# Attention and two MLPs on one core: Vector turns a tile's finished result one step earlier

**Trace summary.** How to read it: one execution, slowest core, us unless ns; L and a number is a source line. 1 busy time by engine, 2 the same in 40 slices (tenths; PEclk the granted TensorE clock), 3 DMA queues, 4 the chain that set the end, 5 groups by cost and what they waited for, 6 DMA issues and landing times.

```text
span 1299.9 us, 18037 instructions
## 1 busy us (share of the span) xinstructions
PE 1284.9 (99%) x5893; PEld 1075.1 (83%) x5893; DVE 1221.6 (94%) x1173; ACT 1142.0 (88%) x1315; POOL 416.2 (32%) x193
## 2 busy tenths in 40 slices
PE   8899999999999999999999999999999999999998
PEld 7788888888888888888888888888888888888876
DVE  6798999999999999999999999999999999999898
ACT  3787998989989989899899898998988989988997
POOL 1534514315135143251350532514505325132000
PEclk9999999999999999999999999999999999999999
DMA  9111130220220302203112022031120220210001
GB/s 338 21 17 33 25 66 19 47 58 9 65 48 17 65 15 49 57 8 65 45 20 65 12 52 57 8 65 41 24 63 10 56 57 1 58 38 20 9 9 17
DMA packets 117733, 56.67 MB, mean 44 GB/s; under 512 B 102848, under 2 KB 104000, under 8 KB 117440
## 3 DMA queue, kind: packets, MB, share of 16 engines
q1 hardware_dynamic: 116640, 56.07, 18.6%
q10 hardware_dynamic: 1056, 0.13, 0.1%
HBM read 16.84 MB, written 6.29 MB: 18 GB/s over the span
## 4 chain that ended last, share of the span: by engine, by line
PE 93%; DVE 5%; ACT 1%; DMA 1%; issue 0%; SPq 0%; ACTq 0%
PE ps L937 38%; PE ps L905 38%; PE ps L786 7%; PE ps L799 7%; DVE gate L669 1%; DVE g_lo L675 1%; PE ps L840 1%; DVE negmax L577 1%; DMA kv_sb<-in_kv 1%; DVE gate L664 0%; PE ps L848 0%; DVE probs L590 0%; ACT gate L479 0%; PE ps L856 0%; PE ps L828 0%
## 5 line engine op out<-in xcount | busy, mean ns | idle before, releaser
L675 DVE TENSOR_TENSOR g_lo<-gate,g_hi 128x1024 fp32r<-128x1024 f32 x384 | 544.5, 1418 | 1.2 <-ACT g_hi L493 1.2
L669 DVE SCALAR_TENSOR_TENSOR gate<-gate,ps 128x1024 f32<-128x1024 f32 x384 | 463.5, 1207 | 9.5 <-ACT gate L487 9.2
L493 ACT ACTIVATE g_hi<-gate 128x1024 fp32r<-128x1024 f32 x384 | 402.7, 1049 | 2.9 <-DVE gate L669 2.7
L361 POOL TENSOR_TENSOR pt_lo<-pt,pt_hi 128x1024 fp32r<-128x1024 f32 x63 | 151.8, 2410 | 612.1 <-ACT pt_hi L435 612.1
L937 PE MATMUL ps<-g_hi,w_hi 128*128 128x512 f32 x768 | 301.1, 392 | 0.9 <-DVE out_sb L682 0.8
L937 PE MATMUL ps<-g_hi,w_lo 128*128 128x512 f32 x768 | 299.5, 390 | 0.0
L937 PE MATMUL ps<-g_lo,w_hi 128*128 128x512 f32 x768 | 296.5, 390 | 0.6 <-DVE g_lo L675 0.6
L356 POOL TENSOR_TENSOR probs<-probs,rinv 128x768 f32<-128x768 f32 x91 | 216.6, 2389 | 109.5 <-DVE rinv L586 109.4
L479 ACT ACTIVATE gate<-ps 128x1024 f32<-128x1024 f32 x192 | 197.1, 1026 | 55.9 <-PE ps L905 55.8
L477 ACT ACTIVATE gate<-ps 128x1024 f32<-128x1024 f32 x192 | 196.2, 1022 | 52.5 <-PE ps L905 51.3
L487 ACT ACTIVATE gate<-gate 128x1024 f32<-128x1024 f32 x187 | 198.6, 1062 | 6.0
(11 more groups left out here) (76 smaller groups left out, 1421.5 us busy)
## 6 DMA issues: line engine op xcount, KB each, us to landing
pt<-turned_p SPq DMA_DIRECT2D x336, 96.0 KB, 2.2
out<-out_sb SPq DMA_DIRECT2D x94, 64.0 KB, 1.8
kv_sb<-in_kv SPq DMA_DIRECT2D x11, 512.0 KB, 8.2
q_in<-in_q SPq DMA_DIRECT2D x88, 64.0 KB, 2.2
w_raw<-in_moe_w_in SPq DMA_DIRECT2D x2, 1024.0 KB, 15.1
kv_sb<-in_kv SPq DMA_DIRECT2D x2, 256.0 KB, 12.4
out_sb<-in_q SPq DMA_DIRECT2D x1, 256.0 KB, 12.9
q_in<-in_q SPq DMA_DIRECT2D x1, 256.0 KB, 12.6
```

The lines of the kernel that those rows point to most:

```text
L361: nc.gpsimd.tensor_tensor(piece(pt_lo, g), piece(pt, g), piece(pt_hi, g).bitcast(F32), ALU.subtract).then_inc(pt_lo_done, 1)
L493: nc.scalar.activation(g_hi[:, n % RING, :], gate[:, n % RING, :], ACT.Copy).then_inc(g_hi_done, 1)
L669: nc.vector.scalar_tensor_tensor(out=gate[:, n % RING, :], in0=gate[:, n % RING, :], scalar=6.0 if mlp == 1 else 1.0, in1=hidden, op0=ALU. ...
L675: nc.vector.tensor_tensor(g_lo[:, n % RING, :], gate[:, n % RING, :], g_hi[:, n % RING, :].bitcast(F32), ALU.subtract).then_inc(g_lo_done, 1)
```

**Timings so far.**

- time, median of 3 runs: 1301.5 us (1301.31 to 1301.7)
- span of the profiled execution: 1299.9 us
- TensorE matmul busy: 1284.9 us (99%)
- Vector busy: 1221.6 us (94%)
- ScalarE busy: 1142.0 us (88%)
- GpSimd busy: 416.2 us (32%)
- chain that ended last: TensorE 93%, Vector 5%, ScalarE 1%
- turn of the result (line 682): 24 times, 708 ns each

**Computes.**

```python
# attention with keys and values pooled 4x4 from an image, 12288 queries, 768 keys, C = 128
kv_flat = kv.reshape(B, H // r, r, W // r, r, C).mean(axis=(2, 4)).reshape(B, -1, C) @ w_sr
k = v = kv_flat
a = softmax(scale * (q @ k.T));  x = a @ v
# first MLP, 128 -> 2048 -> 128
h = x @ w_in
g = h * np.clip(h + 3.0, 0.0, 6.0) / 6.0
y = g @ w_out
# second MLP, 128 -> 2048 -> 128
h = y @ w_in2
g = np.where(h >= 1, h, np.where(h <= -1, 0.0, (h + 1) ** 2 / 4.0))
out = g @ w_out2
```

**Change tried.** Vector's transpose of a tile's finished result moves from the head of the fifth step behind the tile's last pair to the fourth step, where it stands behind the row maximum, if there is one, and in front of the gate product. Nothing else is touched; all waits are the same.

```diff
@@ -76,6 +76,7 @@
     LAG = 4
     SPLIT_LAG = 1
     STEPS = SLOTS + LAG + 2
+    results_at = {slot_of[(2, t, PAIRS - 1)] + LAG: t for t in range(TILES)}
     y_at = {slot_of[(m, t, PAIRS - 1)] + LAG + 1: (m, t) for m in (1, 2) for t in range(TILES)}
 
 
@@ -688,14 +689,14 @@
                     in1=y_hi[:, t % 2, :].bitcast(F32), op0=ALU.mult, op1=ALU.subtract).then_inc(y_lo_done, 1)
 
             def step(n, k):
-                if n in y_at and y_at[n][0] == 2:
-                    take_results(y_at[n][1], k)
                 if n in x_at:
                     x_low(x_at[n], k)
                 if n in y_at and y_at[n][0] == 1:
                     y_low(y_at[n][1], k)
                 if n in scores_at:
                     row_max(*scores_at[n], k)
+                if n in results_at:
+                    take_results(results_at[n], k)
                 if n < SLOTS:
                     gate_value(n, k)
                 if n in first_low_at:
```

**Predicted.** TensorE was taken to bound the kernel; 19 tiles' net loss of +3.8 us, less what scoreless tiles and the long wait give back, made about +3.3 us: 1304.8 us, range 1301.8 to 1307.2.

**After the run.** Run time stayed within half a per cent, up by 0.31%.

The kernel with the turn in front of the gate product takes 1305.51 us, median of 6 runs (1305.26 to 1307.25), against 1301.38 us (1301.24 to 1301.7, 6 runs) for the kernel before beside it: ratio 1.0031, 95% interval 1.0021 to 1.004. It is slower by 4.1 us. The profiled execution took 1305.5 us with a span of 1303.8 us, against a span of 1299.9 us before.

What follows compares the result with a forecast made beforehand.

Steps and rivals of the forecast that it cites:

- The first step: TensorE at the output products' weight loads: waits for the turned result, about 0.12 us per tile, some 3.5 us in all, vanish.
- the one long wait: TensorE's longest wait for the turned result, at most 1.2 us: costs 0.8 to 1 us, removal gives back up to 0.8.
- The second: Vector's fourth step, 19 of 24 tiles: the turn waits for nothing, but costs Vector 0.64 us between row maximum and gate product.
- The third: Gate product to next hidden pair's first weight load, same MLP: margin 0.26 us, so the load comes 0.44 us late.
- The fourth: TensorE's cost of the late hidden-pair load: 0.24 us late cost 0.12 us, so 0.32 us per tile.
- The fifth: Whole kernel: 19 x (0.32 - 0.12) = +3.8 us, less gains in tiles without scores and the long wait; near +3.3 us.

**Why the prediction was right.**

The kernel became slower by 4.1 us (1305.5 against 1301.4 us, ratio 1.0031, interval 1.0021 to 1.004); the forecast was 1304.8 us. The main cause, as forecast: putting the result's turn in front of the gate product delays that product by 0.64 us, and the next hidden pair of the same MLP must wait for it because it overwrites the two banks that the product reads. The trace after has 20 new waits of 0.44 us at that pair's first weight load; the six matmuls there take 1.66 instead of 1.36 us.

- The first step was that TensorE bounds the kernel and that the removed wait, 0.24 us at the load, was worth about 0.12 us per tile. Right: with the turn behind the gate product neither wait is left, the period of a tile falls from 52.14 to 52.02 us, and the kernel takes 1299.1 against 1301.5 us. Only the total, put at some 3.5 us, was too high: removing the wait won 2.4 us, because the one long wait won nothing.
- The second was that the turn itself finds its input ready in the fourth step, since it stands behind a row maximum whose scores come after the result's last addition on TensorE. Right: it starts without idle time.
- The third was the margin: the gate product ended 0.26 us before the load that needs it, so 0.64 us more (with the usual 0.06 us from the product's end to the load) makes the load 0.44 us late. Measured 0.44 us. That this delay alone makes the loss was shown by putting another Vector instruction of the same length there, one that reads no PSUM, and the result's turn behind: the period of a tile is 52.38 us, against 52.37 us with the turn in front (its time, 1307.6 us, is 2.1 us higher; 1.8 us of that lie behind the last of these periods, where Vector, which has more work in that kernel, sets the end). That it is not the order of turn and gate product was shown by keeping that order and moving the row maximum behind: 1299.0 us.
- The fourth was the price: 0.24 us late had cost 0.12 us, so 0.44 us costs 0.32. Measured by the period of a tile it is 0.35 (52.37 us, against 52.02 us in the kernel without waits), of which 0.30 us shows in the six matmuls behind the late load; so the price was put a little too low. The rule held far out: with the load 1.03 us late a tile takes 0.94 us above the kernel without waits, with 1.37 us late 1.24 us above it. The Trainium skill, "TensorE: Matmul & The Clock Gate", in the section "Architectural detail: the array is 16× 32×32, not 1× 128×128", says that TensorE's queue can pull weight loads ahead of matmuls in flight, while Vector and ScalarE work strictly in order. The traces agree: on time, in the kernel before, this load starts at 695.33, 0.22 us before its matmul at 695.55, so a short delay of it is partly hidden, and on Vector everything behind the turn slides by the turn's 0.63 us.
- The fifth was the sum: 19 tiles with 0.20 us each, less about 0.5 us given back at the end, +3.3 us. Here the sizes were a little off, both in the same direction: +4.1 us. The net per tile was 0.23 us (52.37 against 52.14), and the end gave back 0.2 us (185.5 against 185.7 us behind the last mark). Tile 19 lost too, with a wait of 0.42 us for its gate product, though it has no row maximum in that step: Vector runs without a gap there, and already before, that product ended only 0.28 us ahead of its load (1163.20 and 1163.48). The last two tiles had shown no wait that could be given back. The long wait of 0.8 us went away without winning its time, since the last 50 us are bound by Vector: moving only the last five tiles changed nothing that can be measured (1301.2 against 1301.4 us), and two extra instructions of 0.64 us on Vector there cost 1.2 to 1.5 us. The range held the result, and the chance of 0.65 for slower was on the right side.

One claim made later was wrong. Work of 0.64 us put behind the gate product of that step, together with the turn, was expected to end at 1300.4 to 1301.5 us, and the kernel took 1308.3 us: the gate product two steps later has less room than that as well, and its hidden pair waited 0.47 us.

Not tried was giving the second MLP's hidden pairs another pair of banks, which would take away the dependency itself. All eight banks are in use in this stretch.

**What to carry to other kernels.**

Where an engine works through a fixed list and is nearly full, moving an instruction earlier puts back all that stands behind it: look for the first of those that another engine waits for, subtract its margin, and weigh that against the wait that goes. Behind the producer that the bound engine waits for, and before that engine needs its own result, the same instruction can be free: here one place further down the list turned 4.1 us lost into 2.4 us won. That holds for an instruction that is moved there, not for one that is added: 0.64 us of extra work per tile in the same place used up the margin of a later gate product and cost 9 us. And read such a gain in the stretch where the bound engine is the bound; a wait removed where another engine sets the end wins nothing.

**What the runs showed of the hardware.**

The price of a late weight load was smooth over a wide range: waits of 0.17, 0.24, 0.44, 1.03 and 1.37 us cost a tile 0.05, 0.12, 0.35, 0.94 and 1.24 us, nearly the wait less 0.1 us (against the period of the kernel that shows no such wait). On Vector a transpose of 128x512 f32 is recorded with 0.71 us from PSUM and 0.70 us from SBUF, but in both cases the next instruction starts after 0.63 us (696.09 to 696.72 from PSUM, 696.21 to 696.84 from SBUF); one of 128x256 holds the queue for 0.36 us (693.36 to 693.72), so splitting the turn costs about 0.09 us. In the interleaved stretch weight-load waits of up to 0.47 us show as no idle time of the matmuls at all, and one of 1.03 us shows as 0.61, and TensorE's busy share stayed at 99% in a kernel that lost 4.1 us.
